# Separate semaphores for the transfers of q's and of k's parts in a bucketed attention kernel

## The edit

One semaphore for each head slot (16 for each of 6 transfers, 96 in all) becomes two, one for the three transfers of q's parts and one for those of k's (48 each). GpSimd waits for q's before it writes q_hi, and for k's of both slots before it writes k_hi, behind the split of q. TensorE waits for both before the first scores of a head.

```diff
-DIST, CODED = 96, 32
+DIST, CODED = 48, 32
...
-        spread = [sem("spread_even"), sem("spread_odd")]
+        spread_q = [sem("spread_q_even"), sem("spread_q_odd")]
+        spread_k = [sem("spread_k_even"), sem("spread_k_odd")]
...
-                sp.dma_start(dst.bitcast(F32), src[mine, :].bitcast(F32)).then_inc(spread[s], 16)
+                sp.dma_start(dst.bitcast(F32), src[mine, :].bitcast(F32)).then_inc((spread_q, spread_k)[part // 3][s], 16)
...
-            sp.sem_inc(spread[0], DIST)
+            sp.sem_inc(spread_q[0], DIST)
+            sp.sem_inc(spread_k[0], DIST)
...
                 if t == 0:
-                    pe.wait_ge(spread[s], DIST * i + DIST)
+                    pe.wait_ge(spread_q[s], DIST * i + DIST)
+                    pe.wait_ge(spread_k[s], DIST * i + DIST)
                     pe.wait_ge(coded[s], CODED * i + CODED)
...
                 pool.wait_ge(bit_mm, bitted)
-                pool.wait_ge(spread[0], sent)
-                pool.wait_ge(spread[1], sent)
+                for s in range(2):
+                    pool.wait_ge(spread_q[s], sent)
                 ts(q_hi[:], q_raw[:], -SCALE, 1.0, ALU.mult, ALU.mult).then_inc(qk_hi, 1)
                 ts(q_raw[:], q_raw[:], -SCALE, 1.0, ALU.mult, ALU.mult).then_inc(qs_ok, 1)
                 pool.wait_ge(qs_ok, i)
                 tt(q_lo[:], q_raw[:], q_hi[:].bitcast(F32), ALU.subtract).then_inc(qk_lo, 1)
                 wait(k_ld, 16 * i + 16)
+                for s in range(2):
+                    pool.wait_ge(spread_k[s], sent)
                 ts(k_hi[:], k_raw[:], 1.0, 1.0, ALU.mult, ALU.mult).then_inc(qk_hi, 1)
```

## The computation

```python
q_bits = (np.einsum('bhsd,dk->bhsk', q, proj) > 0)      # 6 bits, so 64 buckets
k_bits = (np.einsum('bhsd,dk->bhsk', k, proj) > 0)
mask = q_bucket[:, :, :, None] == k_bucket[:, :, None, :]
scores = np.where(mask, scale * np.matmul(q, k.transpose(0, 1, 3, 2)), -1e9)
attn = np.exp(scores - np.max(scores, axis=-1, keepdims=True))
attn = attn / (np.sum(attn, axis=-1, keepdims=True) + 1e-09)
x = attn @ v                                            # then heads side by side
h = x @ w_in;  sp = softplus(h);  x = (h * tanh(sp)) @ w_out
h = x @ w_in2; x = (P(h) / (Q(h) + 1e-06)) @ w_out2      # P of degree 3, Q of degree 2
```

## The kernel as it stood

| | before |
|---|---|
| time, median of 3 runs | 759.17 us (758.72 to 760.19) |
| profiled execution | 758.43 us, its span 756.6 us |
| TensorE busy | 749.0 us (99%) |
| VectorE busy | 669.9 us (89%) |
| GpSimd busy | 605.4 us (80%) |
| ScalarE busy | 586.3 us (77%) |
| granted clock of TensorE | full in all slices |

### Its profile

The page is one execution under the profiler, slowest core; times in us unless marked ns, Lnnn a source line. Parts: engine busy times, 40 slices in busy tenths (PEclk is TensorE's granted clock), DMA queues, the critical chain, the costliest instruction groups (busy, mean ns, idle before and its releaser), DMA issues.

```text
span 756.6 us, 11605 instructions
## 1 busy us (share of the span) xinstructions
PE 749.0 (99%) x3787; PEld 644.2 (85%) x3787; DVE 669.9 (89%) x754; ACT 586.3 (77%) x1067; POOL 605.4 (80%) x510
## 2 busy tenths in 40 slices
PE   8999999999999999999999999999999999999998
PEld 5999999999998788888888888888788888888886
DVE  6899898998977999999987989989999899859985
ACT  7889989989985777776655767788878887758874
POOL 6778898899746999889775899879988787648873
PEclk9999999999999999999999999999999999999999
DMA  6755765756600233000000012211200100010001
GB/s 188 185 120 146 181 161 121 195 135 148 167 2 1 76 91 100 13 1 1 1 0 1 1 57 83 76 43 55 79 1 1 56 0 1 1 55 2 1 0 56
DMA packets 36476, 49.24 MB, mean 65 GB/s; under 512 B 3865, under 2 KB 22553, under 8 KB 36417
## 3 DMA queue, kind: packets, MB, share of 16 engines
q1 hardware_dynamic: 36416, 48.51, 24.1%
HBM read 26.35 MB, written 3.15 MB: 39 GB/s over the span
## 4 chain that ended last, share of the span: by engine, by line
PE 61%; POOL 4%; DVE 2%; issue 1%; ACT 1%; POOLq 0%
PE bank L659 10%; PE bank L661 10%; PE bank L660 10%; PE bank L686 6%; PE bank L688 6%; PE bank L687 6%; PE bank L696 5%; PE bank L694 5%; PE bank L695 5%; DVE bank L1059 1%; POOL g_lo L1228 1%; POOL t_e L1220 1%; POOL t_g L1211 1%; POOL t_u L1206 1%; POOL x_lo L1241 0%
## 5 line engine op out<-in xcount | busy, mean ns | idle before, releaser
L1048 DVE RECIPROCAL bank<-t_d 128x512 f32<-128x512 f32 x48 | 160.9, 3352 | 12.6 <-ACT t_d L836 12.5
L1228 POOL TENSOR_TENSOR g_lo<-t_g,g_hi 128x512 fp32r<-128x512 f32 x95 | 123.9, 1305 | 60.0 <-ACT g_hi L862 60.0
L1059 DVE RECIPROCAL bank<-t_e 128x512 f32<-128x512 f32 x48 | 160.8, 3350 | 1.5 <-POOL t_e L1220 1.5
L946 DVE TENSOR_SCALAR_CACHE_REDUCE prob<-ps_s 128x768 f32<-128x768 f32 x96 | 90.8, 947 | 3.7 <-PE ps_s L530 1.3
L659 PE MATMUL bank<-x_hi,w_b 128*128 128x512 f32 x240 | 93.5, 390 | 0.4 <-DVE t_g L1056 0.4
L660 PE MATMUL bank<-x_lo,w_b 128*128 128x512 f32 x240 | 93.4, 389 | 0.0
L661 PE MATMUL bank<-x_hi,w_b 128*128 128x512 f32 x240 | 93.4, 389 | 0.0
L726 ACT ACTIVATE prob<-prob,nmax 128x768 f32<-128x768 f32 x96 | 89.8, 936 | 1.6 <-DVE prob L946 0.9
L836 ACT ACTIVATE t_d<-t_u,cst 128x512 f32<-128x512 f32 x48 | 34.8, 725 | 60.2 <-POOL t_u L1206 38.6
L862 ACT ACTIVATE g_hi<-t_g 128x512 fp32r<-128x512 f32 x96 | 60.0, 625 | 27.7 <-DVE t_g L1062 25.8
L1206 POOL TENSOR_TENSOR t_u<-t_u,t_e 128x512 f32<-128x512 f32 x48 | 63.0, 1314 | 16.0 <-ACT t_u L823 15.2
(11 more groups left out here) (169 smaller groups left out, 2160.6 us busy)
## 6 DMA issues: line engine op xcount, KB each, us to landing
w_raw<-moe_w_in_dram SPq DMA_DIRECT2D x32, 256.0 KB, 2.7
w_raw<-moe_w_out_dram SPq DMA_DIRECT2D x32, 256.0 KB, 2.7
q_raw<-q_dram SPq DMA_DIRECT2D x8, 384.0 KB, 4.8
k_raw<-k_dram SPq DMA_DIRECT2D x8, 384.0 KB, 5.0
v_raw<-v_dram SPq DMA_DIRECT2D x16, 192.0 KB, 3.9
qa<-q_hi SPq DMA_DIRECT2D x16, 192.0 KB, 3.0
out_dram<-w_raw SPq DMA_DIRECT2D x12, 256.0 KB, 2.1
qb<-q_hi SPq DMA_DIRECT2D x15, 192.0 KB, 2.6
```

The source lines that it names most:

```text
L946: nc.vector.tensor_scalar(prob[:, t % 3, :].rearrange("p (o k) -> p o k", o=2), ps_s[:, t % 2, :, 0:HALF], MASKED, FAR, ALU.min, ALU.min, ...
L1048: nc.vector.reciprocal(inverse[:, :], t_d[:]).then_inc(rc_ok, 1)
L1059: nc.vector.reciprocal(inverse[:, :], t_e[:, j, :]).then_inc(rc_ok, 1)
L1228: tt(g_lo[:, f % 4, :], t_g[:, f % 2, :], g_hi[:, f % 4, :].bitcast(F32), ALU.subtract).then_inc(gl_ok, 1)
```

## Expected

The prediction took TensorE to bound the attention part, gains coming only where it waits for GpSimd's splits early on. Its terms, 0.75 + 0.2 + 0.2 = 1.15 us less, gave 758.0 us, 80% range 756.8 to 759.4.

## Measured

The changed kernel takes 756.6 us (median of 6 runs, 756.14 to 756.82); the kernel before, run beside it, 759.44 us (6 runs, 758.72 to 760.19).

What follows compares the result with a forecast made beforehand.

Steps and rivals of the forecast that it cites:

- pair 1's term: Early in the kernel, GpSimd starts pair 1's q_hi 1.49 us earlier; TensorE gains 0.75 us and 0.2 us.
- the q sums: TensorE's q bit sums of pair 1 start at 18.27, not 19.12: 0.85 us less about 0.1, so 0.75.
- the k sums: Pair 1's k_lo ends at about 20.3 rather than 21.80 us, freeing some 0.2 us more on TensorE.
- The path: All of the 1.15 us gained lies on TensorE's saturated path, so it should reach the kernel's end.
- The sum: Gains at pair 1's q sums, its k sums and pair 2: 0.75 + 0.2 + 0.2 = 1.15 us less.
- Pair 2: GpSimd starts pair 2's q split up to about 2.5 us earlier, but TensorE hardly waited there: 0.2 us gained.
- The two things put at zero: TensorE's added wait before each head's first scores, counted zero, and k_hi's new wait in pair 2, over by then.
- The sixteen added waits of TensorE: Strongest rival: issue gaps of 0.15 us each, 2.4 us against 1.15 gained, 760.4 us; slower by over 0.2%: chance 0.07.
- The new wait ahead of k_hi: For pair 2, GpSimd's new wait for k's parts is already over when k_hi's turn comes.

Runs made afterwards that it cites:

- the two first traces: The first profiled executions of the kernel before and of the changed kernel, 758.43 and 756.55 us.
- another kernel: Early split for pair 2 alone; against the changed kernel, GpSimd waits for k's parts ahead of q's split for the other pairs: 759.03 us, ratio 0.999.
- 12 matmuls in the gap: Kernel with k's wait put back, plus 12 matmuls with unread results on TensorE before pair 1's q bit sums: 759.12 us, ratio 0.9999.
- 8 or 12 matmuls in the gap: Kernel with k's wait put back, plus 8 or 12 unread matmuls before pair 1's q bit sums: 758.86 us (ratio 1.0) or 759.12 us (0.9999).

## Afterwards

### Why the prediction had the right mechanism and too small a gain

**The main cause.** The change takes away GpSimd's wait for k's transfers ahead of the split of q for pair 1, at the end of the prologue, and with it TensorE's wait for q_lo before the bit sums of that pair. With the early split for pair 1 alone the kernel took 757.22 us against 759.36, 2.1 us of the 2.6 that the whole change gave beside it; with k's wait put back and all else of the change kept it took 759.1.

**The step that failed: the size of pair 1's term.** It was put at 0.75 us for the q sums and 0.2 for the k sums, from a hold of 1.49 us (GpSimd's wait ahead of q_hi) in the one trace at hand; with the early split for pair 1 alone the kernel took 2.1 us less. That trace is of an execution at the short end. In the four other traces in which q still waited for k's parts the hold was 2.18, 2.97, 2.99 and 2.99 us. Two things move it. The last transfer, kb<-k_lo, landed later: it took 5.1 to 6.4 us from its issue over all eight traces, in a stretch in which the DMA moves 2.66 MB in 12 us (5 to 17 us, before the change). And the prologue ended sooner, so that GpSimd was free 0.3 to 0.6 us earlier than in the trace at hand and TensorE reached its first scores at 11.82 to 12.02 us, not 12.42. Where TensorE's clock stayed full, a hold of 1.49 us made it 0.72 us late, 2.18 us made it 1.45, and 2.97 us 2.25: GpSimd's hold less 0.7 to 0.8 us. By these the median hold of the five traces, 2.97 us, is worth about 2.2 us (an estimate), beside the 2.1 us measured for pair 1 alone.

**The path was right.** The wait lies on TensorE's saturated path: in eight executions whose times spread over 5.8 us, what is left after the end of the prologue and the lateness out of pair 1 are taken off spreads over 0.75 us. Within the two first traces, though, the 0.75 us for the q sums came to 0.40 at the scores behind them, for TensorE ran into the next wait, 0.30 us for VectorE's pt_lo. In those two traces pair 1 is worth 0.72 us and not 0.95.

**The starting point.** The sum was subtracted from the median, 759.17, though its terms came from an execution of 758.43 us. Over six runs each the changed kernel lies within 0.7 us (756.14 to 756.82) and the kernel before within 1.5 (758.72 to 760.19), so a single trace of the latter is the weaker witness.

**A term that was not in the sum: the clock.** When q_lo kept TensorE idle for 2.19 us, its granted clock fell to 0.50, which is 1.2 of its 2.4 GHz, and stayed there for about 3 us of the work that followed; with 2.40 us of idleness in another kernel it stayed for about 6. With the same hold and 12 matmuls in the gap the clock stayed full and the loss was 2.25 us, not 3.26. The Trainium skill, TensorE: Matmul & The Clock Gate, "HAM oscillation — how this bites in real kernels", describes this: a wait for data lets the clock gate drop to half rate, and the matmuls behind it run slow. The traces agree, with granted clocks of 0.50 behind two such waits, and these waits were shorter than the 3 to 5 us of the page's example. The fall is a small part of the median gain. By the mean granted clock of each run it came in 8 of 22 runs of the kernel before, which took 760.02 us or more, and in none of 17 runs with the early split for pair 1. The median of the other 14 runs is 759.12 us, still 2.3 us above the changed kernel's 756.8; the mean of all 22 is 759.62, and that of the 14 is 759.02, so of the 2.8 us between the means about 0.6 goes with the fallen clock (an estimate). With 8 or 12 matmuls in the gap no run had it, but the medians were 758.86 and 759.12 us, beside 758.8 for the kernel before.

**Pair 2.** It was put at 0.2 us, with GpSimd up to about 2.5 us earlier. The whole hold of 3.77 us went away, and between the two first traces this is worth 0.5 us: from the first q sum to the second k_lo sum TensorE took 5.79 us before and 5.30 after. With pair 1 alone early the hold was 3.76 us and the stretch 5.76. But where pair 1 had made TensorE 1.45, 2.25 or 3.26 us late, the hold in pair 2 was 2.38, 2.41 or 2.21 us and the stretch 5.30 or 5.31, as if there were none. So pair 2's term shows only where pair 1 is on time or nearly so (0.72 us late in the trace before). That fits the medians, which are not clear of noise here: 0.4 us between pair 1 alone and the whole change (757.22 and 756.8), 0.3 us for pair 2 alone (759.03 against 759.36).

**The two things put at zero.** The sixteen added waits of TensorE, by which the kernel would have taken 760.4 us at 0.15 us each, cost nothing that can be measured: with them and the old order of GpSimd's waits the ratio to the kernel before was 0.9993 (0.9984 to 1.0002). The new wait ahead of k_hi was over in pair 1 and cost 0.23 us of GpSimd's time in pair 2, none of TensorE's. The wait of q for k came of the shared semaphore. The Trainium skill, DMA: Bandwidth & Descriptors, "Why a DMA increments its semaphore by 16 and not by 1", says that only the full count means that the data is there; a count of six transfers thus says nothing of the first three. Here q_hi of pair 1 waited on kb<-k_lo, the last of the six, in all five traces with the old order.

**The prologue.** The first scores came 0.77 us earlier in the changed kernel's trace. It was not the change's doing: with the early split for pair 1 alone they came at 12.71 us, later than the 12.42 before.

What makes the time of kb<-k_lo to landing vary by 1.3 us at an unchanged place in the queue, and what moves the end of the prologue, stay open; neither was tried.

### What to carry to other kernels

Give a semaphore shared by several transfers one count for each consumer that needs only some of them, above all where the queue is full and the last landing varies: the early consumer is then free of the latest transfer's scatter, and here the spread of the times shrank with the median (0.7 us over six runs, from 1.5). Two waits that follow each other on one engine need not add up: removing the first can uncover the second, as it did with pair 2. A wait read from one trace is one draw; where it ends on a transfer in a crowded stretch, take its size as a range, and compare the traced execution's own time with the median before subtracting. A stall of TensorE may cost more than its length (3.26 us against 2.25 at the same hold), so look at the granted clock in the stretch behind it, and at the mean granted clock of every run.

### What the runs showed of the hardware that was not expected

The transfer kb<-k_lo of pair 1's prologue, 192 KB and issued between 9.92 and 10.39 us in every trace, took these times to land with k's wait put back and with the early split for pair 1 alone (the view of the transfers issued from 9 to 11 us; the last column is us to landing):

```profile
kb<-k_lo SPq DMA_DIRECT2D x1, 192.0 KB, 6.1
```

```profile
kb<-k_lo SPq DMA_DIRECT2D x1, 192.0 KB, 5.1
```

TensorE's granted clock fell to 0.50 in the course of 2.19 us of idleness in one execution and of 2.40 us in another. The engine was busy again from 20.00 and 20.28 us on, but the clock stayed there for some 3 us more in the one and some 6 in the other.
